# The second of four sequences in six token tiles of 512 instead of eight of 384

**Profiler page.** The page is one execution under the profiler, slowest core; times in us unless marked ns, Lnnn a source line. Parts: engine busy times, 40 slices in busy tenths (PEclk is TensorE's granted clock), DMA queues, the critical chain, the costliest instruction groups (busy, mean ns, idle before and its releaser), DMA issues.

```text
span 591.4 us, 10584 instructions
## 1 busy us (share of the span) xinstructions
PE 577.7 (98%) x3564; PEld 536.3 (91%) x3564; DVE 449.3 (76%) x1140; ACT 319.7 (54%) x771; POOL 94.5 (16%) x99
## 2 busy tenths in 40 slices
PE   8999999999999999999999999999998999999996
PEld 5978888888888899999999999999998999999996
DVE  4689888877776688887998777678886677776672
ACT  2674646554546565555556454656557455565450
POOL 0710302020202010211022020102201111011111
PEclk9999999999999999999999999999999999999999
DMA  8429956241510005211011010016104954355000
GB/s 311 162 65 196 386 191 202 94 153 54 189 53 24 2 11 190 104 39 37 29 36 34 2 32 0 4 31 227 49 2 156 360 175 133 126 189 198 28 28 28
DMA packets 42365, 64.03 MB, mean 108 GB/s; under 512 B 4518, under 2 KB 31991, under 8 KB 42300
## 3 DMA queue, kind: packets, MB, share of 16 engines
q1 hardware_dynamic: 38556, 56.72, 29.6%
q0 software_dynamic: 3744, 6.52, 3.1%
HBM read 40.74 MB, written 26.63 MB: 114 GB/s over the span
## 4 chain that ended last, share of the span: by engine, by line
PE 89%; DVE 5%; issue 2%; SPq 1%; ACT 1%; DMA 1%; POOLq 0%; DVEq 0%; ACTq 0%
PE bank L305 69%; PE bank L1420 4%; PE bank L1460 3%; PE bank L1363 3%; PE bank L1375 2%; PE bank L1348 2%; DMA first_partner<-in_x 1%; PE bank L1651 1%; PE bank L1432 1%; DVE xt L999 0%; PE bank L1473 0%; SPq L528 0%; DVE square L1150 0%; PE bank L1660 0%; PE bank L1661 0%
## 5 line engine op out<-in xcount | busy, mean ns | idle before, releaser
L305 PE MATMUL bank<-k,wv 128*128 128x384 f32 (+1 forms) x768 | 159.0, 357 | 0.0
L305 PEld LDWEIGHTS bank<-k,wv 128*128 128x128 f32 x768 | 137.1, 188 | 11.2
L305 PE MATMUL bank<-xk,wk 128*128 128x384 f32 (+1 forms) x564 | 119.6, 357 | 0.0
L687 POOL DMA_INDIRECT dispatched<-rows,slot x54 | 57.7, 1069 | 351.0 <-DVE slot L1121 339.4
L305 PEld LDWEIGHTS bank<-xk,wk 128*128 128x128 f32 x564 | 100.1, 188 | 7.5
L818 ACT ACTIVATE relu<-bank 128x384 f32<-128x384 f32 (+1 forms) x130 | 68.6, 530 | 69.0 <-PE bank L305 52.5
L1150 DVE TENSOR_TENSOR square<-relu 128x384 f32<-128x384 f32 (+1 forms) x129 | 78.2, 608 | 28.2 <-ACT relu L818 23.6
L813 ACT ACTIVATE k<-square 128x384 fp32r<-128x384 f32 (+1 forms) x129 | 72.2, 560 | 17.0 <-DVE square L1150 16.8
L1145 DVE TENSOR_TENSOR k<-square,k 128x384 fp32r<-128x384 f32 (+1 forms) x128 | 77.2, 603 | 3.4 <-ACT k L813 3.4
L305 PE MATMUL bank<-down_w,he 128*128 128x256 f32 x576 | 72.0, 284 | 0.0
L305 PEld LDWEIGHTS bank<-down_w,he 128*128 128x128 f32 x576 | 70.4, 191 | 0.0
(11 more groups left out here) (151 smaller groups left out, 770.5 us busy)
## 6 DMA issues: line engine op xcount, KB each, us to landing
out_rows<-blank SPq DMA_DIRECT2D x16, 768.0 KB, 4.6
raw_up<-in_moe_w SPq DMA_DIRECT2D x8, 1024.0 KB, 5.4
raw_down<-in_moe_w SPq DMA_DIRECT2D x8, 1024.0 KB, 9.4
got<-dispatched SPq DMA_DIRECT2D x18, 409.5 KB, 3.1
x_area<-in_x SPq DMA_DIRECT2D x12, 384.0 KB, 5.9
y<-in_x SPq DMA_DIRECT2D x9, 384.0 KB, 6.6
dispatched<-blank SPq DMA_DIRECT2D x1, 3276.0 KB, 20.6
first_partner<-in_x SPq DMA_DIRECT2D x3, 384.0 KB, 6.0
```

The costliest lines, as they stand in the source:

```text
L305: done = nc.tensor.matmul(bank, w, x, start=first and i == 0, stop=last and i == len(terms) - 1)
L687: nc.gpsimd.indirect_dma_start(out=slots_dram, out_offset=bass.IndirectOffsetOnAxis(ap=slot[:, g:g + 1], axis=0), in_=rows[:, g, :], in_of ...
```

**Old kernel.**

| | before |
|---|---|
| median of three runs | 593.54 us |
| the profiled execution | 593.21 us |
| its span in the trace | 591.4 us |
| PE (TensorE matmul) busy | 577.7 us, 98% |
| PEld (weight load) busy | 536.3 us, 91% |
| DVE (VectorE) busy | 449.3 us, 76% |
| ACT (ScalarE) busy | 319.7 us, 54% |
| POOL (GpSimd) busy | 94.5 us, 16% |
| mean granted TensorE clock | 0.999 |
| chain that ended last | PE 89%, DVE 5%, issue 2% |

**Reference program.**

```python
X = np.fft.fft(x, axis=1)
x = np.fft.fft(X, axis=2).real                    # [4, 3072, 256]
xk = mu_k * x + (1.0 - mu_k) * x_prev             # x_prev: the token before
xr = mu_r * x + (1.0 - mu_r) * x_prev
k = np.maximum(xk @ w_k, 0.0)                     # 256 -> 1024
v = k * k @ w_v                                   # 1024 -> 256
x = (1.0 / (1.0 + np.exp(-(xr @ w_r))) * v).reshape(B * S, D)
logits = x @ w_gate                               # 8 experts
for i in range(N):
    e = expert_idx[i]
    if counts[e] < capacity:
        disp[e, counts[e]] = x[i]
        ...
h = np.maximum(np.einsum('ecd,edf->ecf', disp, w1), 0.0)
y = np.einsum('ecf,efd->ecd', h, w2)
out[i] = gate_w[i] * y[expert_idx[i], pos[i]]     # kept tokens only
```

**Modification.** The list of tiles per sequence is 6, 6, 8, 8 instead of 6, 8, 8, 8. Everything else follows from that list: widths, offsets, the tile on which each transform stage falls, the number of groups routed per tile.

```diff
@@ -43,7 +43,7 @@
 TOK = 512
 GRP = TOK // P
 NARROW = 3 * P
-TILES = [SEQ // TOK] + [SEQ // NARROW] * (BATCH - 1)
+TILES = [SEQ // TOK] * 2 + [SEQ // NARROW] * (BATCH - 2)
 NTILE = sum(TILES)
 NTOK = BATCH * SEQ
 PLACES = [(b, t) for b in range(BATCH) for t in range(TILES[b])]
```

**After the run.** Faster: a run takes 1.1% less time than it did.

The kernel after takes 586.49 us, the median of five runs (586.33 to 586.73), against 593.54 before: 7.05 us less, a ratio of 0.9886 with a 95% interval of 0.9872 to 0.9900. The profiled execution has a span of 584.6 us where it had 591.4.

The account below looks back on a forecast made before the run. TensorE was taken to bound the kernel; 7.4 us less in the second sequence and 0.5 us back in the third made net 6.9 us, 593.5 to 586.6 us. It predicted 586.7 us, range 585.5 to 588.3.

Parts of the forecast that it names:

- Reading the cost off the first sequence: Second sequence: five later tiles as in the first, 152.67 us, plus opening tile 26.6 us; together 179.3 us, 7.4 us less.
- A little is lost per instruction.: Down matmuls ending the first sequence's tiles: a wide one has 1.33 times the columns for 1.31 times the time.
- The small matmuls and waits around each tile also come six times instead of eight.: Second sequence: fewer tiles mean fewer small matmuls and waits; no separate size, included in the 7.4 us less.
- busy without a break worth naming: First and second sequences: TensorE bounds the kernel and has practically no idle time; no size given.
- About 1 us later still fits, barely.: Second sequence's opening: VectorE prepares 512 columns instead of 384; its last-tile gating can slip about 1 us before routing matmuls.
- The term of 0.5 us for the third sequence's opening: Third sequence's opening routes a wide tile: four more small matmuls of 0.126 us, giving 0.5 us back.
- The strongest way to the other side: Second sequence's opening and transform tiles under reloads: stalls over a microsecond in six tiles, about 595 us; slower chance 0.02.

**Why the prediction was right.**

**The outcome and its cause.** The change makes the kernel 7.05 us faster (593.54 to 586.49), and the gain arises in the second sequence, which TensorE spends 179.21 instead of 186.63 us on, 7.42 us less. The same tokens need 216 fewer large matmuls, which is 2.7 us by an experiment, and fewer tiles, and a wide tile covers a round trip of the routing that a narrow one does not, which is 1.6 us by experiments and about 2.3 by the tile lengths. About 0.5 us of the 7.42 is routing that moved to the third sequence. The rest is read from the timelines and not tested.

**Reading the cost off the first sequence was the step that carried the forecast.** The prediction took the first sequence, tiled in six already, as the picture of the second: 152.67 us for its five later tiles and 26.6 us for an opening one, 179.3 us together. Measured were 152.61 and 26.60 us. The change in whole time, forecast at 6.9 us, was 7.05.

**"A little is lost per instruction."** The prediction had 226.7 ns for a matmul of 512 columns and 173.3 ns for one of 384. The 128 columns between them take 53.4 ns, 0.417 ns each, which is one column per cycle at the 2.4 GHz level of the clock (granted 1.00 in the sequence). At that rate 512 columns last 213.3 ns and 384 last 160.0, and 13.3 ns are left over in both. Cutting each wide down matmul of the second sequence in two, 288 more instructions for the same columns, made that sequence 3.66 us longer, 12.7 ns for each matmul with its weight load. The change drops 8 x 108 - 6 x 108 = 216 such matmuls: 216 x 12.7 ns = 2.7 us, the largest part that an experiment confirmed. The Trainium skill, "TensorE: Matmul & The Clock Gate", section "Back-to-back issue gap", gives about 2.5 ns beside the columns for an isolated matmul at the high clock; by that figure 216 of them would be an estimated 0.5 us. These float32r matmuls, each with a weight load of its own, show 12.7 ns, and the measurement decides.

**"The small matmuls and waits around each tile also come six times instead of eight."** This was half right. The waits do. The routing matmuls do not: four go with each group of 128 tokens, 216 in both kernels, and only their 25th group left the second sequence. The prediction also called TensorE busy without a break worth naming. It was not: in the second sequence it stood idle for 2.6 us before and 0.3 after. This cost the forecast nothing, since the measured length of a wide tile already held whatever waits such a tile has.

In a narrow tile of before, the counting matmuls of the routing came 0.52 us after the matmuls ahead of them were due to end, and 0.15 us in a wide one. Putting the counts two matmuls later in the narrow kernel brought next to nothing, 592.56 against 593.05 us: the wait turned up again, up to 0.36 us, where the program looks whether all experts are full. With that look put behind six more matmuls as well, a plain narrow tile fell from 20.82 to 20.49 us, while a wide one with the same edits stayed at 26.6. So it is one round trip, from the routing matmuls by ScalarE and VectorE to the counts and on to the look. The 16 large matmuls beside it last 16 x 0.1733 = 2.8 us in a narrow tile and 3.6 us in a wide one. An estimate of the trip is 1.9 us to the counts (from the first of the eight matmuls behind the routing matmuls) and 1.45 from there to the first weight load behind the look, as the run with the counts alone moved shows it: about 3.4 us, which only the wide tile covers.

With both moved, the second sequence fell by 1.64 us in the kernel with narrow tiles there and by 0.07 in the one with wide tiles, so 1.6 of the 7.42 us are shown to be this wait. At 0.33 us in each of seven tiles it would be 2.3 us. In two of the seven, the second of the two pairing tiles and the tile with step 1, the edit gained 0.08 us at most, because VectorE's gated output of the tile before then came later than the routing (TensorE idle for 0.37 and 0.32 us). There the 0.33 us rest on the gap that the timeline shows and not on a run.

**The remainder.** About 2.4 of the 7.42 us are left when 2.7 and 2.3 are taken off. Some 0.5 is the moved group of routing. The last four tiles, with pairing and transform, gave up another 0.5: before, they exceeded plain tiles of their width by 20.10 us in sum, after by 19.56. The wait for VectorE's gated output, 0.8 us in the weight loads of the narrow kernel, is gone after, and that for the transform's last sums in the tile with step 3 fell from 0.6 to 0.3 us. Of the other 1.4 us, 0.6 is the gap ahead of the counts that no edit removed: 0.19 us in a narrow tile with the counts and the look moved, 0.15 in a wide one, seven times against five. For the last 0.8 us there are only small switches between kinds of matmul, which come oftener in eight tiles than in six. No experiment took any of these parts alone; they are worked out from rows and not shown.

**"About 1 us later still fits, barely."** This was the term that might have taken something back, since VectorE had to prepare 512 columns at the opening of the second sequence. VectorE's gating of the last tile started at 210.78 instead of 209.74 us, 1.04 us later, and the routing matmuls at 212.21 instead of 211.58, without idle time. The large matmuls ahead of them had grown as well. It cost nothing: the opening tile took 26.60 us.

**The term of 0.5 us for the third sequence's opening was too large.** Sixteen routing matmuls instead of twelve did take 0.46 us more there (1.76 against 1.30 from start to start; the prediction priced them by a row's modelled length, 0.126 us each, where from start to start it is 0.11). But the gate matmuls behind them, which had been held up (2.46 us for twelve), now took 2.18 us. The opening tile went from 20.62 to 20.84 us, 0.22 us in all.

**The strongest way to the other side did not come.** It said that the opening of the second sequence and the wide transform tiles, under the reloads of the first expert's rows, might stall TensorE by over a microsecond in each of six tiles, which would have given about 595 us. The opening tile took the 26.60 us that the sum gave it. The transform tiles of the second sequence took 32.93, 32.59 and 33.86 us, those of the first, without the reloads, 32.96, 32.56 and 33.88.

**A difference behind the change.** From the third sequence's second tile to the end of the span it is 175.06 us after and 174.68 before, with the same work. One wait for VectorE in the expert layer, 1.9 instead of 1.5 us, is of that size. In a second trace of the kernel after, that wait was 1.5 us again and the stretch 174.69 us, so the difference is scatter and no effect of the change.

**What to carry to other kernels.**

When part of a kernel already runs in the form that a change gives to another part, its tile lengths from start to start are a good forecast, since they hold per-instruction costs and waits together: here 179.3 us forecast and 179.21 measured. Count separately what goes with tokens rather than with tiles, since it may only move to a neighbour. A wider tile gains in two ways, by fewer instructions and by more cover for a side chain of fixed length. Moving the first wait of such a chain only uncovered the next one here, so a test has to move both, and a third (VectorE's gated output) still showed behind them in two tiles.

**What was not expected of the hardware.**

Each 128x128 float32r matmul with its own weight load cost about 13 ns beside its columns at 256, 384 and 512 columns alike: 120.0, 173.3 and 226.7 ns from start to start. Whether the matmul or its weight load asks for them no run here shows. And a PE busy for 183.93 of 186.50 us still had 7.4 us to give in that stretch: the busy share counts the 13 ns of every matmul, and it hid half of the 0.52 us gap ahead of the counts.
